# The opening of a linear-attention and two-layer-MLP kernel: the order of the first four tiles' turns, tables and scores is changed, and u comes by one broadcast transfer

### What does this kernel compute?

```python
# r, k, v: (4, 8, 768, 48); w, u: (8, 48)
for t in range(S):
    cur = einsum('bhd,bhe->bhde', u * k[t], v[t])
    y[t] = einsum('bhd,bhde->bhe', r[t], state + cur)
    state = w * state + einsum('bhd,bhe->bhde', k[t], v[t])
x = y as rows (3072, 384)
h = maximum(x @ w_in, 0); x = (h * h) @ w_out              # d_ff 2048
h = x @ w_in2                                              # d_ff 1024
solu = h * softmax(h)
out = (layernorm(solu) * g_ln) @ w_out2
```

### What was edited?

TensorE's order in the opening becomes: turns 0 and 1, scores 0, turn 2, scores 1, tables, turn 3, outputs 0, scores 2, outputs 1, scores 3, update 0, outputs 2, outputs 3. u is written to all partitions by one broadcast DMA, in place of one row by DMA, a spreading matmul and a copy by ScalarE. The first scaling is done in two halves, of r and of k, with the first sum between them, and the first warming is four products on zeroed data in place of two.

```diff
-WARM_FIRST, WARM_WAITS = 2, (0, 0, 0, 0, 0, 0, 0)
+WARM_FIRST, WARM_WAITS = 4, (0, 0, 0, 0)
...
-            nc.gpsimd.memset(f32(g_hi[:, 0]), 0.0).then_inc(warm_ready, 1)
-            pool.wait_ge(warm_ready, 1)
+            nc.gpsimd.memset(f32(g_hi[:, 0, 0:P]), 0.0).then_inc(warm_ready, 1)
+            nc.gpsimd.memset(f32(g_hi[:, 0, P:]), 0.0).then_inc(warm_ready, 1)
+            pool.wait_ge(warm_ready, 2)
...
-                    pool.wait_ge(u_ready, 1)
+                    pool.wait_ge(ld_u, 16)
...
-            act.dma_start(u_all[0:1], u_row.partition_broadcast(1)).then_inc(ld_u, 16)
-            act.wait_ge(u_spread, 1)
-            nc.scalar.activation(u_all[:], ps[:, 3, 0:DM], ACT.Copy).then_inc(u_ready, 1)
+            act.dma_start(u_all[:], u_row.partition_broadcast(P)).then_inc(ld_u, 16)
...
             diagonal(0)
+            diagonal(1)
+            mixed(0)
+            mixed(1)
             k_decays()
-            mixed(0)
-            diagonal(1)
-            mixed(1)
...
+            def scale_first(a):
+                if a == 0:
+                    dve.wait_ge(k_decayT_ready, 2)
+                dve.wait_ge(early_turned, a + 1)
+                last = nc.vector.tensor_tensor(rk_of(0, 0)[0:KR, a], ps[0:KR, a], flat_decay[:, a], ALU.mult)
+                if a:
+                    last.then_inc(rkT_scaled, 1)
...
-            scale(0)
+            scale_first(0)
...
             sum_ruk(0, 0)
+            scale_first(1)
+            sum_ruk(1, 1)
             scale(1)
-            sum_ruk(1, 1)
+            mask(0, 0)
             scale(2)
-            mask(0, 0)
             sum_ruk(2, 2)
+            mask(1, 1)
             scale(3)
-            mask(1, 1)
-            link(nc.vector.tensor_tensor(w_chunk[:], up[:, :, HALF:HALF + 1].to_broadcast([P, PAIRS, 2]),
-                                         up[:, :, 0:HALF:HALF // 2], ALU.mult))
...
-                    nc.tensor.matmul(ps[:, bank], g_hi[:, 0, 0:P], g_hi[:, 0], start=True, stop=True)
+                    nc.tensor.matmul(ps[:, bank].rearrange("p (a n) -> p a n", n=P), g_hi[:, 0, 0:P],
+                                     g_hi[:, 0:1, 0:P].to_broadcast([P, BLOCKS, P]), start=True, stop=True)
...
-            for _ in range(WARM_FIRST):
-                nc.tensor.matmul(ps[:, 4, 0:512], g_hi[:, 0, 0:P], g_hi[:, 0, 0:512], start=True, stop=True)
-            pe.wait_ge(init_dve, 2)
-            pe.wait_ge(ld_u, 16)
-            nc.tensor.matmul(ps[:, 3, 0:DM], relu[0:1, 0:P], u_all[0:1], start=True, stop=True).then_inc(u_spread, 1)
+            warm(4, WARM_FIRST)
             pe.wait_ge(pool_ready, POOL_SETUP)
             early_turn(0)
-            warm(4, WARM_WAITS[0])
-            pe.wait_ge(u_ready, 1)
             early_turn(1)
             scores(0, 0)
+            early_turn(2)
+            scores(1, 1)
+            pe.wait_ge(k_decayT_ready, 2)
             for q in range(PAIRS):
                 nc.tensor.transpose(ps[:, 7, q * P:(q + 1) * P], decay[:, 1, q], ident[:])
...
             last.then_inc(decayT_done, 1)
-            early_turn(2)
+            early_turn(3)
+            early_outputs(0)
+            pe.wait_ge(k_decay_ready, 2)
+            scores(2, 2)
+            early_outputs(1)
+            scores(3, 3)
+            update_early(0)
             warm(0, WARM_WAITS[1])
-            scores(1, 1)
-            pe.wait_ge(k_decay_ready, 2)
-            early_turn(3)
-            warm(6, WARM_WAITS[2])
-            scores(2, 2)
-            early_outputs(0)
-            warm(6, WARM_WAITS[3])
-            scores(3, 3)
-            early_outputs(1)
-            update_early(0)
...
```

More of the change, by code:

```diff
@@ L53 @@
 EPS_SUM, EPS_VAR = 1e-9, 1e-6
-WARM_FIRST, WARM_WAITS = 2, (0, 0, 0, 0, 0, 0, 0)
+WARM_FIRST, WARM_WAITS = 4, (0, 0, 0, 0)
 POOL_SETUP = 5
-POWERS_DONE, SETUP = 11, 13
+POWERS_DONE, SETUP = 10, 12
 SMALL = 7
@@ L256, in build @@
         ld_w2 = [sem(f"ld_w2_{i}") for i in range(7)]
-        u_spread, u_ready = sem("u_spread"), sem("u_ready")
         init_dve = sem("init_dve")
@@ L769, in _ @@
             link(nc.vector.memset(w_col[:], 1.0))
-            link(nc.vector.memset(relu[0:1, 0:P], 1.0))
             link(nc.vector.memset(powers[:, :, 0:1], 1.0))
@@ L783, in _ @@
             link(nc.vector.tensor_copy(decay[:, 0, :, 0:HALF], down[:, :, HALF:0:-1]))
+            link(nc.vector.tensor_tensor(w_chunk[:], up[:, :, HALF:HALF + 1].to_broadcast([P, PAIRS, 2]),
+                                         up[:, :, 0:HALF:HALF // 2], ALU.mult))
+            assert count[0] == SETUP + 1, count
+            flat_decay = decay[0:KR].rearrange("p a q n -> p a (q n)")
+            def scale_first(a):
[5 more added lines that the diff above has]
+                    last.then_inc(rkT_scaled, 1)
             def scale(j):
-                if j == 0:
-                    dve.wait_ge(k_decayT_ready, 2)
-                dve.wait_ge(early_turned, j + 1)
                 b = turned_bank(j)
-                nc.vector.tensor_tensor(rk_of(j, j)[0:KR], ps[0:KR, b:b + 2],
-                                        decay[0:KR].rearrange("p a q n -> p a (q n)"), ALU.mult).then_inc(rkT_scaled, 1)
+                source = ps[0:KR, b:b + 2]
+                dve.wait_ge(early_turned, 2 * j + 2)
+                nc.vector.tensor_tensor(rk_of(j, j)[0:KR], source, flat_decay, ALU.mult).then_inc(rkT_scaled, 1)
             def sum_ruk(i, j):
@@ L1017, in _ @@
             sum_ruk(0, 0)
+            scale_first(1)
+            sum_ruk(1, 1)
             scale(1)
-            sum_ruk(1, 1)
+            mask(0, 0)
             scale(2)
-            mask(0, 0)
             sum_ruk(2, 2)
+            mask(1, 1)
             scale(3)
-            mask(1, 1)
-            link(nc.vector.tensor_tensor(w_chunk[:], up[:, :, HALF:HALF + 1].to_broadcast([P, PAIRS, 2]),
-                                         up[:, :, 0:HALF:HALF // 2], ALU.mult))
-            assert count[0] == SETUP + 1, count
             sum_ruk(3, 3)
@@ L1136, in early_turn @@
                                                     skip_group_check=True)
-                last.then_inc(early_turned, 1)
+                    last.then_inc(early_turned, 1)
             def early_outputs(j):
@@ L1357, in _ @@
             last.then_inc(decayT_done, 1)
-            early_turn(2)
-            warm(0, WARM_WAITS[1])
-            scores(1, 1)
-            pe.wait_ge(k_decay_ready, 2)
-            early_turn(3)
-            warm(6, WARM_WAITS[2])
-            scores(2, 2)
-            early_outputs(0)
-            warm(6, WARM_WAITS[3])
-            scores(3, 3)
-            early_outputs(1)
-            update_early(0)
-            warm(0, WARM_WAITS[4])
+            early_turn(3)
[5 more added lines that the diff above has]
+            update_early(0)
+            warm(0, WARM_WAITS[1])
             early_outputs(2)
-            warm(0, WARM_WAITS[5])
+            warm(0, WARM_WAITS[2])
             early_outputs(3)
-            warm(0, WARM_WAITS[6])
+            warm(0, WARM_WAITS[3])
             block_of(0, True, True)
```

### Where does the old version spend its time?

The page is one execution under the profiler, slowest core; times in us unless marked ns, Lnnn a source line. Parts: engine busy times, 40 slices in busy tenths (PEclk is TensorE's granted clock), DMA queues, the critical chain, the costliest instruction groups (busy, mean ns, idle before and its releaser), DMA issues.

```text
span 666.5 us, 15112 instructions
## 1 busy us (share of the span) xinstructions
PE 660.4 (99%) x5722; PEld 561.9 (84%) x5722; DVE 424.5 (64%) x764; ACT 278.2 (42%) x449; POOL 191.5 (29%) x173
## 2 busy tenths in 40 slices
PE   8999999999999999999999999999999999999998
PEld 7788878888888888888888888888899999999998
DVE  5987765455545453554544444567788888888873
ACT  5644434232432333322423243444455555555552
POOL 6844550333304430333224000001123333222210
PEclk9999999999999999999999999999999999999999
DMA  7446630233223330234023020120244444444431
GB/s 239 143 120 194 187 97 2 84 85 105 63 60 93 94 83 0 83 108 112 29 72 96 26 88 0 56 72 32 88 157 151 150 156 163 157 150 151 150 121 47
DMA packets 45834, 67.69 MB, mean 102 GB/s; under 512 B 4833, under 2 KB 35042, under 8 KB 45794
## 3 DMA queue, kind: packets, MB, share of 16 engines
q1 hardware_dynamic: 44000, 62.41, 30.3%
q10 hardware_dynamic: 1794, 4.72, 2.4%
HBM read 46.93 MB, written 20.19 MB: 101 GB/s over the span
## 4 chain that ended last, share of the span: by engine, by line
PE 98%; DVE 1%; issue 0%; DMA 0%; ACT 0%; SPq 0%; DVEq 0%
PE ps L1067 19%; PE ps L1069 18%; PE ps L1068 18%; PE ps L1270 15%; PE ps L1317 10%; PE ps L1323 5%; PE ps L1058 2%; PE ps L1062 2%; PE ps L1059 2%; PE ps L1103 2%; PE ps L1191 1%; PE ps L1092 1%; PE ps L1134 1%; PE ps L1184 1%; DMA rkv<-tok 0%
## 5 line engine op out<-in xcount | busy, mean ns | idle before, releaser
L900 DVE SCALAR_TENSOR_TENSOR ps<-ps,relus 128x512 f32<-128x512 f32 x96 | 67.1, 698 | 176.9 <-ACT relus L649 176.9
L649 ACT ACTIVATE relus<-ps 128x512 f32<-128x512 f32 x96 | 57.4, 598 | 238.7 <-PE ps L1069 235.1
L499 POOL TENSOR_TENSOR rkT<-rkT,decay 112x512 f32<-112x512 f32 x40 | 53.8, 1367 | 221.9 <-DMA rkT<-rk 221.4
L1067 PE MATMUL ps<-xT_hi,win_hi 128*128 128x512 f32 x270 | 105.2, 389 | 0.0
L1068 PE MATMUL ps<-xT_lo,win_hi 128*128 128x512 f32 x270 | 105.0, 389 | 0.0
L1069 PE MATMUL ps<-xT_hi,win_lo 128*128 128x512 f32 x270 | 105.0, 389 | 0.0
L1067 PE MATMUL ps<-g_hi,wout_hi 128*128 128x512 f32 x252 | 100.7, 399 | 0.1
L1069 PE MATMUL ps<-g_hi,wout_lo 128*128 128x512 f32 x252 | 98.2, 390 | 0.0
L1068 PE MATMUL ps<-g_lo,wout_hi 128*128 128x512 f32 x252 | 98.1, 389 | 0.0
L1270 PE MATMUL ps<-win_hi,xs 128*128 128x512 f32 x288 | 81.3, 391 | 0.0
L534 POOL TENSOR_TENSOR xs<-x2T,xs 128x384 fp32r<-128x384 f32 x24 | 24.4, 1018 | 165.4 <-ACT xs L694 165.4
(11 more groups left out here) (200 smaller groups left out, 1130.4 us busy)
## 6 DMA issues: line engine op xcount, KB each, us to landing
rkv<-tok SPq DMA_DIRECT2D x20, 576.0 KB, 5.2
ln_turned<-rkT SPq DMA_DIRECT2D x22, 512.0 KB, 2.7
rkT<-rk SPq DMA_DIRECT2D x40, 192.0 KB, 3.4
xT_hi<-ln_turned SPq DMA_DIRECT2D x44, 128.0 KB, 2.6
xT_lo<-ln_turned SPq DMA_DIRECT2D x44, 128.0 KB, 2.6
out<-rkv SPq DMA_DIRECT2D x24, 192.0 KB, 2.5
x_heads<-y_heads SPq DMA_DIRECT2D x40, 96.0 KB, 4.1
xT<-x_heads SPq DMA_DIRECT2D x20, 192.0 KB, 2.4
```

The costliest lines, as they stand in the source:

```text
L499: last = nc.gpsimd.tensor_tensor(mine, mine, decay[0:KR, a, :, HALF // 2:HALF // 2 + HALF].unsqueeze(2).to_broadcast([KR, PAIRS, 2, HALF]) ...
L649: nc.scalar.activation(relu, ps[:, HB0 + f % 2], ACT.Relu).then_inc(relu_done, 1)
L900: nc.vector.scalar_tensor_tensor(out=square, in0=square, scalar=0.0, in1=relu, op0=ALU.max, op1=ALU.mult).then_inc(square_done, 1)
L1067: nc.tensor.matmul(out_ap, w_hi, x_hi, start=first, stop=False)
```

### How fast was the old version?

| what | value |
|---|---|
| time, median of 3 runs | 669.4 us (667.57 to 669.96) |
| the profiled execution's own time | 668.24 us |
| its span | 666.5 us |
| TensorE (PE) busy | 660.4 us, 99% |
| VectorE (DVE) busy | 424.5 us, 64% |
| ScalarE (ACT) busy | 278.2 us, 42% |
| GpSimd (POOL) busy | 191.5 us, 29% |
| share of the chain that ended last, PE | 98% |

### Faster or slower?

Run time stayed within half a per cent, up by 0.33%.

The kernel became slightly slower: 670.96 us median against 668.56 in the same series, ratio 1.0033 (95% interval 1.0023 to 1.0043). The medians differ by 2.4 us, and the interval of the ratio is 1.5 to 2.9 us. A second series gave 671.16 against 669.77, ratio 1.0023 (1.0014 to 1.0032), 1.4 us. The profiled execution took 671.37 us.

What follows compares the result with a forecast made beforehand. TensorE was taken to bound almost the whole span, so only the opening's end could shift: tile 0 to +0.6 us, warming up to 1.5 us back, sum -1.5 to +0.8, likely +0.2, giving 669.2 us, range 667.4 to 670.8.

Steps and rivals of the forecast that it cites:

- the price of the u transfer: At the first token tile: 0.2 MB of u at 344 GB/s is 0.57 us, so the tile lands 0 to +0.6 us later.
- TensorE's wait for the tile: In the opening: the turn waits for the token tile, landing at 4.51 us, not for the spreading product or u's copy.
- the shift of the first hidden product: End of the opening: first product of the first layer, at 25.59 us; its shift is the whole outcome, nothing behind changes.
- the sum allowed -1.5 to +0.8: Whole opening: its terms together shift the first product of the first layer by -1.5 to +0.8 us, most likely near +0.2.
- the moved tables and the new order of turns, scores and outputs win nothing: Opening: tables (1.60 us) move before the fourth turn, which starts within 0.2 us of before; last mask ends near 23.7 us.
- the 1.1 us foreseen: Third turn of the opening: it and its scaling come about 1.1 us earlier, as the tables move behind it.
- one strongest way to the slower side: Opening: u delays the first tile and its turns run slow for longer, +2 us, 671.5 us, still no 0.5%.
- better warming: First two turns, 5.46 us against 1.77 and 1.97 for one later: better warming could return up to about 1.5 us.

### Why was the prediction wrong?

**The main cause.** The kernel became slower by 2.4 us in one series and 1.4 in another because of how u is loaded. The change loads u by one DMA that reads the same 1.5 KB row of HBM for each of the 128 partitions, beside the first token tile. That makes the tile land 1.6 us later (the first turn starts at 6.26 us in place of 4.65), and u itself is ready for GpSimd only at 7.39 us in place of 5.22, which holds the second scaling, and with it the third turn, for another 0.6 us. With everything else of the change kept and only u loaded again as one row, spread by a product and copied, the first turn was back at 4.65 us and the kernel took 669.69 us against 669.28 for the kernel before (ratio 1.0009, interval 0.9996 to 1.0021). With the old order and only u by broadcast, the first turn started at 6.33 us and the kernel took 670.12 us (1.0014, interval 1.0004 to 1.0024). With all of the change it took 670.96 against 668.56 (1.0033, interval 1.0023 to 1.0043), and 671.16 against 669.77 (1.0023, interval 1.0014 to 1.0032). The starts of the turns show the mechanism; the times, taken in three series whose intervals in part overlap, do not fix its price to better than about 1 us.

**The step that failed: the price of the u transfer.** The prediction took the 0.2 MB of u at the 344 GB/s of the stretch in which it runs, 0.57 us, as the most by which the first tile could be late. The tile was late by 1.61 us in one trace and 1.52 in a second (6.26 and 6.13 against 4.65 and 4.61). A transfer of the same size from 128 different rows, in place of 128 times one row, put the first turn at 5.46 us, 0.81 late, against the 0.57 estimated. The other half went with the repeated row: from 4 to 6 us the DMA engines moved 128 GB/s with the one row and 324 to 367 with different rows. So the bytes explain about half, and the rate of this broadcast could not be taken from a stretch of ordinary loads.

The Trainium skill, page "DMA: Bandwidth & Descriptors", section "Queues, rings and completion order", says that each DMA engine takes turns, packet by packet, between the queues that have work for it. The trace is in keeping with that, though it was not read packet by packet: the tile's loads were issued from 1.43 us and u's from 1.48, on another queue, and the tile landed 1.6 us later with u beside it.

**What was left out: who needs u, and when.** The prediction followed TensorE's wait for the tile and said that u was not what the turns wait for. That holds for the first two turns alone. In the new order VectorE does the second sum before the second scaling, and the sum needs GpSimd's products of u. After the change the chain of waits runs from u (1.48 to 7.22 us) through four of GpSimd's operations of 1 us and the sum to the scaling at 12.01, and the third turn had 0.88 us of idle time before it. With the second sum put behind the second scaling, the time from the end of the second turn to the first hidden product fell from 16.06 and 16.20 us to 15.51. With u sent behind the first tile on the same queue, the first turn was on time (4.49 us), but that time grew to 16.90, and the kernel was as slow as with the change (1.0024, interval 1.0015 to 1.0033). Moving the late transfer only moved the wait.

**What was right.** The difference was sought in the shift of the first hidden product, and the change shows there: 25.59 to 27.46 us, and 25.56 to 27.59 in second traces. That is 1.9 to 2.0 us, where the sum allowed -1.5 to +0.8. Behind that point nothing of the change shows: the rest of the span took 640.9 and 642.2 us in the two traces of the kernel before, and 642.1 and 641.3 in the two of the changed one. So single executions can differ by 1.3 us there, and of the 3.1 us between the two first profiled executions only 1.9 lie in the opening. That the moved tables and the new order of turns, scores and outputs win nothing was right as well. In the new order with u by row, the third turn began 1.42 us behind the end of the second, in place of 2.53, which is the 1.1 us foreseen. The fourth began 5.91 us behind it, in place of 5.87, and the first hidden product 15.50, in place of 15.48. The third turn's gain is given back at the tables, which now stand before the fourth.

The prediction named one strongest way to the slower side: u delays the first tile and the turns run slow for longer, together +2 us and 671.5 us. Half of it came about. The tile was late, but the changed kernel's first two turns were not slower: 5.14 and 5.26 us, against 5.46. The late sum took their place, so that 671.5 lies near the 670.96 measured is in part luck. The range ended at 670.8, 0.2 us under the result.

**What is not settled: the length of the first two turns.** The same 64 products took 5.14 to 6.62 us in the nine traces (one of them with 0.38 us of waiting for the second tile), because each product first takes about 421 ns and later 273, and the moment of the step differs. The granted clock reads 1.00 (2.4 GHz) in all these stretches, so it does not show the step. The kernel before stepped at about 8.2 us in both of its traces and the changed kernel at about 9.2 in both of its own, though it had sat idle for 3 us before its first turn; the other five, each traced once, stepped between 9.2 and 12.3. What sets the moment, and what part the four warming products have in it, no run shows; the up to 1.5 us that the prediction allowed for better warming did not come. The Trainium skill, page "TensorE: Matmul & The Clock Gate", part 1, says that the number of slow products at the start differs from run to run of one kernel; here the two kernels that were traced twice repeated the moment of the step within 0.1 us, and no run shows whether the five others would. It makes single traces uncertain by about 1 us, and it is why the shares of the cause are read from the start of the first turn and from the time behind the second, which repeat within 0.15 us.

### What carries over to other kernels?

The broadcast of one row of HBM to 128 partitions was not priced by its bytes here: measure it, or load the row once and spread it on chip if engines are idle there (in the kernel before, one product of 1.61 us while the tile was under way and a copy of 0.49 beside the first turn). A transfer that no waiting engine needs yet still shares the DMA engines with the transfer that an engine waits for. When an in-order engine's program is rearranged, ask of each operation moved forward what it waits for, since a sum that nobody needs yet can hold a scaling that the next stage does.

### What did the runs show of the hardware that was not expected?

- With one row read 128 times, all DMA engines together moved 128 and 129 GB/s for 2 us, where the same bytes from 128 rows of another tensor left 324 and 367.
- TensorE can halt inside a run of products without a wait, near 62 us: 0.91 us and none in two traces of the same kernel, 0.64 and 0.22 us in two of the changed one. A line of the latter:

```profile
63.54 0.25 PE L1199 MATMUL ps<-rkT,state 48*48 48x64 f32 x1 [0.64 <-issue]
```

  The profile names no releaser. The Trainium skill, page "Runtime: NRT & Kernel Launch", section "Instruction fetch mechanics", says that an engine fetches its instructions in blocks by DMA, mostly hidden; whether that is what halts TensorE here, no run shows.
